# Routing's tail in another order: earlier tile copies, three rank products, tables loaded ahead, the slot table behind the barrier

## The diff under test

Seven things are moved or changed. (1) ScalarE copies and squares tiles 4 to 7 one step of the hidden products earlier. (2) The ranks of a unit come from three products (two for a unit of one tile): VectorE makes the running sums `earlier` for it, four additions behind `hit`; unit 1's ranks stand two blocks of outward products later. Ranks of tiles 8 to 11 use the PSUM banks `acc`. (3) `choose` compares the logits with their maximum, and makes `shifted` after `hit`. (4) For tiles 8 to 11, ScalarE loads the table of the square root before the tile's square and that of the exponential behind the roots, each by a call on one element, and copies to `x_cols` ahead of the root. (5) The first weight matrix of routed slot 1 is split in this tail, in four pieces on ScalarE and GpSimd, not in the slots' own loop. (6) The totals product, the constants and the slot table are made at the start of `routed_experts`, before `x_lo(0, 0)`. (7) In the slots, `x_lo` makes the low part first and the gates and tokens behind it, and the loads wait for other counts.

```diff
@@ -723,27 +724,18 @@
...
-        seen = [sb(f"seen{i}", [P, E]) for i in range(len(UNITS) + 1)]
-        new_hits = sb("new_hits", [P, E])
+        seen = [sb(f"seen{i}", [P, E]) for i in range(len(UNITS))] + [seen_all]
+        earlier = sb("earlier", [P, GT, E])
...
             return hid[t - 2 * GT] if 2 * GT <= t < TT - 1 else logits
+
+        def rank_bank(t):
+
+            return acc[t - 2 * GT] if t >= 2 * GT else logits
...
@@ -828,6 +817,11 @@
                     pool.indirect_dma_start(
                         out=rows, out_offset=bass.IndirectOffsetOnAxis(ap=pos_i[:, t:t + 1], axis=0),
                         in_=out[:, t, :], in_offset=None).then_inc(s_scat, 16)
+                for c in {1: (0, 1), 2: (2,), 3: (3,)}.get(u, ()):
+                    pool.wait_ge(s_hi_after, c + 1)
+                    pool.tensor_tensor(lo[1][0][:, c * PC:(c + 1) * PC], raw[0][:, c * PC:(c + 1) * PC],
+                                       hi[1][0][:, c * PC:(c + 1) * PC].bitcast(F32), ALU.subtract).then_inc(s_lo_after, 1)
+            pool.wait_ge(s_lo_after, GT)
...
+            def ready(func, n):
+
+                act.activation(warmed[:, n:n + 1], ones[0:1, 0:1], func).then_inc(s_warmed, 1)
+
+            def w1_after(c):
+
+                if c == 0:
+                    act.wait_ge(s_raw2[0][0], 16)
+                act.activation(hi[1][0][:, c * PC:(c + 1) * PC], raw[0][:, c * PC:(c + 1) * PC], ACT.Copy).then_inc(s_hi_after, 1)
+
...
-                    if TAIL + 3 <= st < TAIL + 3 + GT:
-                        columns(st - TAIL - 3 + GT)
-                        square(st - TAIL - 3 + GT)
-                        if st == TAIL + 2 + GT:
+                    if TAIL + 2 <= st < TAIL + 2 + GT:
+                        columns(st - TAIL - 2 + GT)
+                        square(st - TAIL - 2 + GT)
+                        if st == TAIL + 1 + GT:
                             roots(1)
                 exps(1)
                 for t in range(2 * GT, TT):
-                    u = unit_of(t)
+                    ready(ACT.Sqrt, 2 * (t - 2 * GT))
                     square(t)
-                    roots(u)
                     columns(t)
-                    exps(u)
+                    roots(unit_of(t))
+                    ready(ACT.Exp, 2 * (t - 2 * GT) + 1)
+                    if t < TT - 1:
+                        w1_after(t - 2 * GT + (t > 2 * GT))
+                    if t == 2 * GT:
+                        w1_after(1)
+                    exps(unit_of(t))
...
@@ -1020,12 +1031,21 @@
                 lg = bank_of(a)[:, LG:LG + n * E].rearrange("p (t e) -> p t e", e=E)
                 dve.wait_ge(s_lg, b)
                 rstep(dve.tensor_reduce(top[:, a:b], lg, AX.X, ALU.max))
-                dve.tensor_tensor(shifted[:, a:b, :], lg, top[:, a:b].unsqueeze(2).broadcast_to([P, n, E]), ALU.subtract).then_inc(s_sh, 1)
-                dve.wait_ge(s_sh, u + 1)
+                wide = top[:, a:b].unsqueeze(2).broadcast_to([P, n, E])
                 flat = hit[:, a:b, :].rearrange("p t e -> p (t e)")
-                rstep(dve.tensor_scalar(flat, shifted[:, a:b, :].rearrange("p t e -> p (t e)"), 0.0, None, ALU.is_ge))
+                rstep(dve.tensor_tensor(hit[:, a:b, :], lg, wide, ALU.is_equal))
                 rstep(dve.tensor_tensor_scan(order[:, 0:n * E], again[:, 0:n * E], flat, 0.0, ALU.mult, ALU.add))
                 dve.scalar_tensor_tensor(flat, order[:, 0:n * E], 1.0, flat, ALU.is_equal, ALU.mult).then_inc(s_hit, 1)
+                dve.tensor_tensor(shifted[:, a:b, :], lg, wide, ALU.subtract).then_inc(s_sh, 1)
+                if n > 1:
+                    dve.wait_ge(s_hit, u + 1)
+                    for i in range(n):
+                        before = earlier[:, i - 1, :] if i else seen[u][:, :]
+                        into = earlier[:, i, :] if i < n - 1 else seen[u + 1][:, :]
+                        last = dve.tensor_tensor(into, before, hit[:, a + i, :], ALU.add)
+                        last.then_inc(s_seen, 1)
+                        seen_count[0] += 1
+                        dve.wait_ge(s_seen, seen_count[0])
...
@@ -1040,15 +1060,13 @@
...
-                rstep(dve.tensor_tensor(place[:, 0:n * E], bank_of(a)[:, RK:RK + n * E], hit[:, a:b, :].rearrange("p t e -> p (t e)"), ALU.mult))
+                rstep(dve.tensor_tensor(place[:, 0:n * E], rank_bank(a)[:, RK:RK + n * E], hit[:, a:b, :].rearrange("p t e -> p (t e)"), ALU.mult))
...
-                if n > 1:
-                    rstep(dve.tensor_reduce(new_hits[:, :], hit[:, a:b, :].rearrange("p t e -> p e t"), AX.X, ALU.add))
-                    dve.tensor_tensor(seen[u + 1][:, :], seen[u][:, :], new_hits[:, :], ALU.add).then_inc(s_seen, 1)
-                else:
+                if n == 1:
                     dve.tensor_tensor(seen[u + 1][:, :], seen[u][:, :], hit[:, a, :], ALU.add).then_inc(s_seen, 1)
-                dve.wait_ge(s_seen, u + 1)
+                    seen_count[0] += 1
+                    dve.wait_ge(s_seen, seen_count[0])
...
-                dve.wait_ge(s_tot, 1)
-                rstep(dve.tensor_tensor(enough[:, :, :], logits[0:1, RK + E:RK + 2 * E].unsqueeze(2).broadcast_to([1, E, EXTRA]),
-                                        limit[:, :, :], ALU.is_gt))
...
-                dve.tensor_scalar(slot_expert[:, E:SLOTS], slot_f[:, :], float(E - 1), None, ALU.min).then_inc(experts_known, 1)
-                dve.tensor_scalar(slot_row[:, E:SLOTS], slot_g[:, :], float(E * REGION), None, ALU.min).then_inc(experts_known, 1)
...
                 pe.wait_ge(s_out, LAST * AC + t + 1)
                 if t == GT or t == TT - 1:
-                    pe.wait_ge(s_pos, t // GT)
+                    pe.wait_ge(s_pos, 1 if t == GT else 2)
+                    pe.wait_ge(s_sh, 1 if t == GT else 2)
...
@@ -1184,18 +1189,15 @@
 
                 a, b = UNITS[u]
                 n = b - a
-                bank = bank_of(a)
+                bank = rank_bank(a)
                 pe.wait_ge(s_hit, u + 1)
-                if u:
-                    pe.wait_ge(s_seen, u)
-                tokens = lambda c: hit[:, a:a + c, :].rearrange("p t e -> p (t e)")
-                mm = pe.matmul(bank[:, RK:RK + n * E], upper[:, :], tokens(n), start=True, stop=False, skip_group_check=True)
-                for d in range(1, n):
-                    mm = pe.matmul(bank[:, RK + d * E:RK + n * E], ones[:, :], tokens(n - d), start=False, stop=False,
-                                   skip_group_check=True)
-                for d in range(n):
-                    mm = pe.matmul(bank[:, RK + d * E:RK + (d + 1) * E], ones[:, :], seen[u][:, :], start=False, stop=True,
-                                   skip_group_check=True)
+                pe.wait_ge(s_seen, (u + 1) * GT if u < 2 else 2 * GT + u - 2)
+                pe.matmul(bank[:, RK:RK + n * E], upper[:, :], hit[:, a:b, :].rearrange("p t e -> p (t e)"), start=True, stop=False,
+                          skip_group_check=True)
+                mm = pe.matmul(bank[:, RK:RK + E], ones[:, :], seen[u][:, :], start=False, stop=True, skip_group_check=True)
+                if n > 1:
+                    mm = pe.matmul(bank[:, RK + E:RK + n * E], ones[:, :], earlier[:, 0:n - 1, :].rearrange("p t e -> p (t e)"),
+                                   start=False, stop=True, skip_group_check=True)
                 mm.then_inc(s_rank, 1)
...
             def last_expert(e, q):
...
+                        if f == 3 and j == 0:
+                            rank(1)
                         if f == 1:
-                            if j == 0:
-                                rank(1)
                             if j >= 2:
                                 rank(unit_of(t - 2))
                             if j >= 1:
@@ -1241,9 +1243,6 @@
...
                 turn_tile(TT - 1)
                 score(TT - 1)
                 rank(unit_of(TT - 1))
-                pe.wait_ge(s_seen, len(UNITS))
-                pe.matmul(logits[:, RK + E:RK + 2 * E], ones[:, :], seen[len(UNITS)][:, :], start=True, stop=True,
-                          skip_group_check=True).then_inc(s_tot, 1)
...
                     if there(s - 2):
-                        sp.wait_ge(s_xlo, s - 1)
+                        sp.wait_ge(s_meta, s * 2 - 2)
                     sp.dma_start(x_in[q][:, :], rows[one, :]).then_inc(s_x[q], 16)
                     if there(s - 2):
-                        if there(s - 3):
-                            sp.wait_ge(s_w1, s - 2)
+                        if there(s - 4):
+                            sp.wait_ge(s_w1, s - 3)
                         load_matrix(sp, w1, KD, e, raw[1 - q][0], s_raw[1 - q][0])
...
         def _(pool):
+            pool.memset(one8[:, :], 1.0).then_inc(s_const, 1)
+            pool.iota(limit[:, :, :], pattern=[[REGION, E], [P, EXTRA]], base=P, channel_multiplier=0,
+                      allow_small_or_imprecise_dtypes=True).then_inc(s_const, 1)
```

(96 more changed lines are left out.)

## The computation

```python
def _moe_ref(x, w_gate, w1, w2):          # N, D, E, F = 1536, 384, 8, 1024
    ...                                   # P: [N, E], eight rounds of row and column sums
    for e in range(E):
        h = np.maximum(x @ w1[e], 0.0)
        ye = h @ w2[e]
        out += P[:, e:e + 1] * ye
    return out.astype(np.float32)

def _moe2_ref(x, expert_emb, tau, w1, w2):
    N, D = x.shape
    E = expert_emb.shape[0]
    xn = x / (np.linalg.norm(x, axis=-1, keepdims=True) + 1e-06)
    en = expert_emb / (np.linalg.norm(expert_emb, axis=-1, keepdims=True) + 1e-06)
    logits = xn @ en.T / tau
    expert_idx = np.argmax(logits, axis=1)
    logits_shift = logits - logits.max(-1, keepdims=True)
    probs = np.exp(logits_shift)
    probs /= probs.sum(-1, keepdims=True) + 1e-09
    gate_w = probs[np.arange(N), expert_idx]
    out = np.zeros((N, D), dtype=np.float32)
    for e in range(E):
        mask = expert_idx == e
        if not mask.any():
            continue
        h = np.maximum(x[mask] @ w1[e], 0.0)
        out[mask] = gate_w[mask, None] * (h @ w2[e])
    return out.astype(np.float32)

def reference(**kwargs):
    ...
    attn_out = _attn_ref(**attn_kwargs)
    B, H, S, D = attn_out.shape
    x = np.ascontiguousarray(attn_out.transpose(0, 2, 1, 3)).reshape(B * S, H * D)
    x = _moe_ref(x=x, **moe_kwargs)
    return _moe2_ref(x=x, **moe2_kwargs)
```

## Where the time went without the edit

| | us |
|---|---|
| median of 3 runs (1212.86 to 1214.83) | 1212.97 |
| the profiled execution's own time | 1214.65 |
| its span in the trace | 1212.9 |
| TensorE busy (matmul) | 1155.0 (95%) |
| VectorE busy | 506.1 (42%) |
| ScalarE busy | 447.2 (37%) |
| GpSimd busy | 244.2 (20%) |
| mean granted TensorE clock | 0.973 |

### Its profile

The page is one execution under the profiler, slowest core; times in us unless marked ns, Lnnn a source line. Parts: engine busy times, 40 slices in busy tenths (PEclk is TensorE's granted clock), DMA queues, the critical chain, the costliest instruction groups (busy, mean ns, idle before and its releaser), DMA issues. The chain is left out here.

```text
span 1212.9 us, 18524 instructions
## 1 busy us (share of the span) xinstructions
PE 1155.0 (95%) x6950; PEld 1034.7 (85%) x6950; DVE 506.1 (42%) x945; ACT 447.2 (37%) x918; POOL 244.2 (20%) x247
## 2 busy tenths in 40 slices
PE   6898889999999999999999999999999885999997
PEld 4777769999999998999999899999999784999997
DVE  5777455221222222222122222222212334999996
ACT  4566352212212211221221221222123354888884
POOL 5555162102202211210220221121022110010001
PEclk8999899999999999999999999999999986999999
DMA  9641052220050050022005005002000303999991
GB/s 199 133 70 27 2 190 80 80 103 1 2 183 1 1 183 2 1 86 98 1 1 183 2 1 183 1 1 95 10 1 1 131 34 101 383 353 372 350 371 59
DMA packets 106983, 123.41 MB, mean 102 GB/s; under 512 B 52746, under 2 KB 95407, under 8 KB 106913
## 3 DMA queue, kind: packets, MB, share of 16 engines
q1 hardware_dynamic: 104928, 117.65, 30.4%
q0 software_dynamic: 1984, 4.75, 1.0%
HBM read 98.37 MB, written 25.39 MB: 102 GB/s over the span
## 5 line engine op out<-in xcount | busy, mean ns | idle before, releaser
L969 DVE SCALAR_TENSOR_TENSOR h_lo<-hid,h_hi 128x512 fp32r<-128x512 f32 x168 | 116.2, 691 | 497.8 <-ACT h_hi L847 497.7
L847 ACT ACTIVATE h_hi<-hid 128x512 fp32r<-128x512 f32 x168 | 100.6, 599 | 548.0 <-PE hid L1123 548.0
L798 POOL TENSOR_TENSOR w_lo<-raw,w_hi 128x384 fp32r<-128x384 f32 x128 | 131.2, 1026 | 643.5 <-ACT w_hi L839 643.5
L1136 PE MATMUL acc<-w_hi,h_hi 128*128 128x384 f32 x736 | 249.6, 339 | 0.0
L1136 PE MATMUL acc<-w_hi,h_lo 128*128 128x384 f32 x736 | 249.3, 339 | 0.0
L1136 PE MATMUL acc<-w_lo,h_hi 128*128 128x384 f32 x736 | 248.6, 338 | 0.0
L1123 PE MATMUL hid<-x_hi,w_hi 128*128 128x512 f32 x576 | 227.6, 395 | 0.7 <-issue 0.7
L1123 PE MATMUL hid<-x_hi,w_lo 128*128 128x512 f32 x576 | 227.7, 395 | 0.0
L1123 PE MATMUL hid<-x_lo,w_hi 128*128 128x512 f32 x576 | 227.2, 395 | 0.0
L1136 PEld LDWEIGHTS acc<-w_lo,h_hi 128*128 128x128 f32 x736 | 138.1, 188 | 8.6
L1136 PEld LDWEIGHTS acc<-w_hi,h_hi 128*128 128x128 f32 x736 | 138.1, 188 | 7.8
(11 more groups left out here) (244 smaller groups left out, 1442.5 us busy)
## 6 DMA issues: line engine op xcount, KB each, us to landing
raw<-in_moe_w SPq DMA_DIRECT2D x54, 1536.0 KB, 9.2
rows<-filler SPq DMA_DIRECT2D x8, 2328.0 KB, 16.5
m_x<-rows SPq DMA_DIRECT2D x19, 194.0 KB, 4.6
spread_w<-in_w SPq DMA_DIRECT2D x16, 144.0 KB, 4.1
spread_r<-in_r SPq DMA_DIRECT2D x16, 144.0 KB, 3.7
spread_k<-in_k SPq DMA_DIRECT2D x16, 144.0 KB, 3.9
v_sb<-in_v SPq DMA_DIRECT2D x16, 144.0 KB, 4.0
out_y<-m_y,m_token POOLq DMA_INDIRECT x19, 6.8
```

Source lines behind the costliest of these rows:

```text
L798: pool.tensor_tensor(lo[q][m][:, a:b], raw[m][:, a:b], hi[q][m][:, a:b].bitcast(F32), ALU.subtract).then_inc(s_wlo, 1)
L847: act.activation(h_hi[st % HB][:, :], hid[st % HB][:, :], ACT.Relu).then_inc(s_hhi, 1)
L969: dve.scalar_tensor_tensor(h_lo[st % HB][:, :], hid[st % HB][:, :], 0.0, h_hi[st % HB][:, :].bitcast(F32), ALU.max, ALU.subtract).then_inc ...
L1136: mm = pe.matmul(acc[j][:, 0:DM], a[st % HB][:, j * P:(j + 1) * P], b[q][1][:, f * DM:(f + 1) * DM], start=(f == 0 and x == 0), stop=(f == ...
```

## Measured

New time over old: 0.9928, so faster.

The changed kernel takes 1204.97 us (median of 4 runs, 1203.90 to 1206.93) where the kernel before took 1213.09 beside it (4 runs): a ratio of 0.9928, 95% interval 0.9915 to 0.9941. Both profiled executions are near their medians, the one before 1.6 us above its own: spans of 1212.9 and 1203.5 us.

The account below looks back on a forecast made before the run. At the tail of routing TensorE was taken as bound by short ScalarE and VectorE chains, elsewhere by itself. Terms -4.3 - 2.3 - 0.3 - 1.1 - 0.8 - 1.2 = -10.0, less 0.5 for collisions, gave 1203.5 us, range 1200.0 to 1208.0.

Parts of the forecast that it names:

- the copies: Tiles 4 to 7 copied to x_cols one hidden step earlier: four of five score waits go, -4.3 us.
- all collisions: Allowance of 0.5 us taken off the summed savings of -10.0 us.
- The saving: Idle time taken out at the tail of routing should stay out, since TensorE is the limit before and behind it.
- The ranks of units 0 and 1: Products with all-ones weights: unit 0 loses ten passes, -1.1 us; unit 1 goes from 14 passes to four, -2.3 us.
- unit 1's later place: Wait on hit of 2.6 us gets two more product blocks in front but four VectorE sums behind hit: -0.3 us.
- The last tile: Copy to x_cols no longer behind a 1.28 us table load, though ScalarE will be somewhat late: -0.8 us.
- its warming calls and weight piece: ScalarE gets two warming calls and a weight piece of about 0.84 us per tile, leaving little idle in each 5.6 us.
- The slot table behind the barrier: Totals product and slot table leave the stretch from last scatter to m_x loads: -0.3 us, given back ahead of first x_lo.
- Slot 1's weights split ahead: Removes most of the 1.5 us before slot 1's hidden products: -1.2 us.
- the engine at risk in the tail: Slower case: ScalarE's added work makes the last four tiles' copies 2 us late, among other delays: 1216 us; slower given 0.02.

## Afterwards

### Why the prediction was right, and where its terms were off

The forecast was 1203.5 us, 1200.0 to 1208.0, with 0.95 for faster; 1204.97 us was measured (0.9928 of the time before, interval 0.9915 to 0.9941). The sum was -9.5 us; the two traces differ by 9.4 us, the medians by 8.1.

The main cause is the copies of tiles 4 to 7 to `x_cols`, made one hidden step earlier. Before, TensorE had ended a hidden product and stood 1.07 us before each of four scores, until ScalarE had done that product's activation and then the copy. With the copies earlier that wait is gone, and the stretch from turning tile 4 to scoring tile 7 takes 11.50 us, not 16.72. That figure is 11.50 in every kernel that has the early copies and 16.71 or 16.72 in both that don't. This part alone, in the kernel before, gave a ratio of 0.9952 (0.9931 to 0.9973), about 5.8 us; taken out of the changed kernel, it left only 0.9976 (0.9958 to 0.9994).

The mechanism was as forecast, but that the sum met the traces to 0.1 us is luck. The traces gave 2.6 us more than the terms: 0.9 at the copies, 0.5 at unit 1's ranks, 1.1 at the first slot, for which no term stood, and 0.1 in small differences. They took 2.7 us back: 1.5 by a stall at tile 8 (2.0 us, where 0.5 was set down for all collisions) and 1.2 ahead of routing, where no code was changed.

Point by point:

- The copies, forecast as -4.3 us, gave -5.2. The step was right and the size short: each of the three full periods shrank from 4.36 to 3.03 us, 1.33 and not 1.07, because a wait costs TensorE 0.26 us besides the idle time that the list of waits shows. The matmul behind it doesn't overlap the one before (starts 0.23 us apart back to back, 0.39 us for one alone), and the six passes of a score take 0.69 and not 0.59 us to the next instruction.
- The saving was not given back at the next wait. With the copies alone moved, the wait for unit 1's `hit` stayed 2.61 us. VectorE's chain starts from the last hidden product, and that came earlier as well.
- The ranks of units 0 and 1 from three products were forecast as -1.1 and -2.3 us, with -0.3 for unit 1's later place. Unit 0's stretch gave -1.11 us. Unit 1's gave -3.13, but a good half of that is the clock. The -2.3 was read from passes that ran at 1.2 GHz, and with the copies alone moved the same passes ran at 2.4 and the stretch was already 14.23 us, not 15.86. From there the three products and the later place took it to 12.73: -1.5 us, some 1.1 for ten passes at full clock, as in unit 0, and 0.4 for the place, where the wait fell from 2.61 to 2.24 us. So the term for unit 1's passes was twice too large, and the rest came by the clock, which was down (granted 0.50) for 6.7 us of this stretch before and 3.4 after. With the eight products put back in the changed kernel the two units' stretches grew by 1.1 and 2.7 us, and the clock was down for 6.7 us again.
- How much of the clock's 1.6 us belongs to the copies is not settled. Moving them alone gave it, and putting them back alone in the changed kernel took it away; but with early copies and eight products in the changed kernel it was gone too. Each of these has one trace.
- The last tile, forecast as -0.8 us: -0.85. The table load of 1.28 us is no longer ahead of the copy, but ScalarE is now late by some 0.9 us. The forecast put such a lateness down to its warming calls and weight piece; the weight piece is not the cause. With the split back in the slots' loop, so without the pieces, ScalarE stood idle 1.21 us for VectorE's `shifted` of the tile before, and TensorE still waited 1.35 us for the copy (1.36 with the pieces). Behind that `shifted` come the exponential, a table load of 1.28 us and a warming call, all ahead of the last tile's square.
- The slot table behind the barrier, forecast as no gain: from the last scatter's issue to the loads of rows it was 3.55 us and is 3.45. Before, VectorE ended the table at 1013.5 us and the loads came at 1014.60, 2.6 us after GpSimd had issued its last scatter (1011.05 + 0.96). In the changed kernel VectorE was done at 1003.3 us, and the loads came at 1007.45, still 2.5 us after GpSimd (1004.00 + 0.96). By these two traces the table of 2.3 us had filled a wait that was there anyway; no run moved the table alone.
- Slot 1's weights split ahead, forecast as -1.2 us, gave -1.17 there. The term that failed is what it costs: the sum had 0.5 us for all collisions, and the forecast named ScalarE as the engine at risk in the tail. It was GpSimd and VectorE. While GpSimd subtracts two pieces (1.8 us each), the scan and the multiplication of tile 8's `choose` take 1.67 and 1.72 us, not 0.17 each, and TensorE waits 1.78 us for the result: +2.04 us from turning tile 8 to turning tile 9. Without GpSimd's four subtractions (a kernel that lacks the low part of these weights) this stretch is 5.55 us, not 7.74. With the whole split put back into the slots' loop it is 5.55 as well, and the ratio is 0.9931 (0.9907 to 0.9955): this part of the change gave nothing in sum, and by the stretches it cost about a microsecond.
- Unforeseen are -1.1 us between the turns of slots 0 and 1. The granted clock stands at 0.50 there after the idle barrier; it rose at about 1025.4 us before and 1016.1 after, 6.1 and 4.0 us behind the start of the first hidden products. In all eight traces it rose 3.7 to 6.1 us behind them, and the stretch took 8.0 to 8.2 us where that was at most 4.1 us, and 8.6 to 9.3 where it was 5 or more. The kernel with the copies alone, whose slots are those of before, took 8.16 us too, so this belongs to when the clock rises and not to the slots' code. Only one trace of the kernel before shows 9.28, so it may be that execution's.

The medians moved less than the traces because the profiled execution before was 1.6 us above its median, and since the part ahead of routing, not changed at all, differs from execution to execution: 919.2 to 926.5 us in eight traces. In the slowest of these the granted clock was 0.74 from 50 to 150 us, in the kernel before 0.88. That spread of 7.3 us is larger than any single part of the change.

What stays open: at or behind unit 1's ranks the clock fell to 1.2 GHz in six of eight traces, and it cost 1.55 us where TensorE did the same work with and without it (12.73 and 11.18 us). Both traces of the changed kernel have it, the two kernels with GpSimd's pieces out have not, and those pieces come later than the fall. Nothing here tells whether that is chance.

### What to carry to other kernels

Where the wait list has the same short wait several times in a row, look at the waited engine's order of work: here the copy's input was ready one step before, and moving four calls was worth more than all other parts together (about 5.8 us of 8.1 by the medians). Count such a wait at its length and the restart of the pipeline (here 1.07 + 0.26 us), best by the period between equal instructions. Before the time of small products is put into a sum, look at the granted clock of the rows it is read from: the same 14 passes took 3.0 us at 1.2 GHz and 1.6 at 2.4. And before work is moved into another engine's idle time, see which short operations it will run beside: 1.8 us on GpSimd cost 1.5 us on a VectorE operation of 0.17 us, in the one chain that TensorE waited for.

### What the runs showed of the hardware

GpSimd held VectorE up by operand, not by load. Beside GpSimd's subtraction, whose inputs are both in SBUF, VectorE's operations with two SBUF inputs (`order <- again, hit` and `hit <- order, hit`) lasted until GpSimd's instruction ended. Those with one input in PSUM did not: `hit <- hid, top` took 0.17 us from 982.23 us on, with GpSimd at work since 982.22, and beside GpSimd's last piece (996.21 to 998.02 us) the addition of a whole tile took its usual 0.62 us:

```profile
996.21 1.81 POOL L822 TENSOR_TENSOR w_lo<-raw,w_hi 128x768 fp32r<-128x768 f32 x1 [1.51 <-ACT w_hi L875]
996.58 0.62 DVE L1075 SCALAR_TENSOR_TENSOR x_tok<-acc,probs,x_tok 128x384 f32<-128x384 f32 x1 [0.30 <-PE acc L1229]
...
997.37 0.17 DVE L1063 TENSOR_TENSOR place<-acc,hit 128x8 f32<-128x8 f32 x1
...
997.84 0.22 DVE L1067 TENSOR_TENSOR seen<-seen,hit 128x8 f32<-128x8 f32 x1
```

The last line has two SBUF inputs and starts 0.18 us before GpSimd ends; it takes 0.22 us, not 0.16. No trace here shows the reverse case, GpSimd held up by VectorE. The Trainium skill, page "SBUF — State Buffer", section "Who interferes with whom", says that a VectorE instruction with two SBUF inputs contends with a GpSimd instruction that reads SBUF, that the ports which the two share are an exclusive lock for which the order of issue decides who blocks, and that a VectorE instruction with at most one SBUF input, outside the modes that use two ports, does not contend; by that rule, the trace agrees, with 1.67 and 1.72 us for the first kind and 0.17 for the second.

A change of ScalarE's function table took 1.28 us, and no time beside it shows: in the kernel before, the load ahead of unit 1's root started at 971.64 us, right behind the square, and the root at 972.94. The Trainium skill, page "ScalarE: Activation LUTs", section "What ACT_TABLE_LOAD costs", adds a drain of about 1.38 us to it; no trace here shows one, and the measurement decides.
